# A causal convolution with softmax weights: the weights of four batches in one softmax per group instead of two

### What is the reference?

```python
def _attn_ref(x, weight_gen):            # x [4, 4224, 192], weight_gen [4, 4224, 8, 7], float32
    w = weight_gen - np.max(weight_gen, axis=-1, keepdims=True)
    w = np.exp(w)
    w = w / (np.sum(w, axis=-1, keepdims=True) + 1e-09)
    x_pad = np.concatenate([np.zeros((B, K - 1, D)), x], axis=1)
    x_unf = x_pad[:, idx, :].reshape(B, S, K, H, D // H)     # idx: 7 neighbours of each token
    return np.einsum('bshk,bskhg->bshg', w, x_unf).reshape(B, S, D)

def reference(...):
    x = _attn_ref(...)
    x = _moe_ref(x, ...)       # Fourier transform over tokens and channels, layer norm, MLP
    return _moe2_ref(x, ...)   # rotation by theta, two 4224 x 4224 token products, channel product
```

### What does the change do?

The weights of all four batches of a group lie in one tile and come on one semaphore. Each softmax step is one operation on 2 x 48 x 7 = 672 elements, once per group. `load_w` issues all four loads of the next group behind the first tap of the present group's first half. Maximum and subtraction of the next group stand in the first half of the present group on DVE, sum, reciprocal and product in the second. On ACT the exponential of the next group stands behind the copy `x1s` of the present group's first half, where it stood ahead of it.

```diff
-        win = [alloc(A, f"win{h}", [P, 48, K]) for h in range(2)]
+        win = alloc(A, "win", [P, 2, 48, K])
...
-            def load_w(g, h):
+            def load_w(g):
                 if g:
-                    sp.wait_ge(tap_ready, heads(g - 1, h) + 1)
-                for b in range(2):
-                    sp.dma_start(win[h][...], wgen_v[:, 2 * h + b, ds(3 * g, 3), :]).then_inc(g_in[h], 16)
+                    sp.wait_ge(tap_ready, heads(g - 1, 0) + 1)
+                for h in range(2):
+                    for b in range(2):
+                        sp.dma_start(win[:, h, ...], wgen_v[:, 2 * h + b, ds(3 * g, 3), :]).then_inc(g_in, 16)
...
             for g in range(1, NG):
-                load_w(g, 0)
+                load_w(g)
                 if g > 1:
                     store_x1(g - 2, 1)
                 load_x(g, 0)
-                load_w(g, 1)
                 store_x1(g - 1, 0)
                 load_x(g, 1)
...
-            def convolve(g, h, following):
-                ...
-                order = TAP_ORDER[h]
-                weigh(g, h, order[0])
-                soft(top_weight)
-                weigh(g, h, order[1])
-                dve.drain()
-                soft(shift)
-                weigh(g, h, order[2])
-                weigh(g, h, order[3])
-                soft(total)
-                weigh(g, h, order[4])
-                dve.drain()
-                soft(guard)
-                weigh(g, h, order[5])
-                dve.drain()
-                soft(inverse)
-                dve.drain()
-                soft(first_tap)
+            def convolve_first(g, more=True):
+                order = TAP_ORDER[0]                 # (1, 2, 6, 3, 4, 5)
+                weigh(g, 0, order[0])
+                weigh(g, 0, order[1])
+                if more:
+                    top_weight(g + 1)                # waits for all four loads
+                weigh(g, 0, order[2])
                 dve.drain()
+                if more:
+                    shift(g + 1)
+                for k in order[3:]:
+                    weigh(g, 0, k)
+                first_tap(g, 1)
+
+            def convolve_second(g):
+                order = TAP_ORDER[1]                 # (1, 5, 2, 6, 3, 4)
+                weigh(g, 1, order[0])
+                total(g + 1)                         # waits for the exponential
+                weigh(g, 1, order[1])
                 dve.drain()
+                guard(g + 1)
+                weigh(g, 1, order[2])
                 dve.drain()
+                inverse(g + 1)
+                for k in order[3:]:
+                    weigh(g, 1, k)
                 dve.drain()
+                norm(g + 1)
                 dve.drain()
+                first_tap(g + 1, 0)
...
             def step_a(g, first=False, more=True):
                 for h in range(2):
-                    if more:
-                        exps(g + 1, h)
                     evac_x(g, h)
+                    if more and not h:
+                        exps(g + 1)
                     if h:
                         evac_t(g, 0)
                     elif not first:
                         evac_t(g - 1, 1)
                     evac_a(g, h)
```

More of the change, by code:

```diff
@@ L181, in token_fourier_mixer @@
         x_in = [sem(f"x_in{h}") for h in range(2)]
-        g_in = [sem(f"g_in{h}") for h in range(2)]
+        g_in = sem("g_in")
         w_shift, w_exp = sem("w_shift"), sem("w_exp")
@@ L476, in soft_w @@
             return banks[:, 6 + h, 0:48 * K].rearrange("p (q k) -> p q k", k=K)
[L478 to L482, removed]
+        soft_all = banks[:, 6:8, 0:48 * K].rearrange("p h (q k) -> p h q k", k=K)
+        soft_max = banks[:, 6:8, 48 * K:48 * K + 48]
+        soft_sum = banks[:, 6:8, 48 * K + 48:48 * K + 96]
         def tap_w(h, k):
@@ L506, in _ @@
         def _(sp):
-            def load_w(g, h):
+            def load_w(g):
                 if g:
-                    sp.wait_ge(tap_ready, heads(g - 1, h) + 1)
-                for b in range(2):
-                    sp.dma_start(win[h][:, 24 * b:24 * b + 24, :].rearrange("p (j h) k -> p j (h k)", j=3),
-                                 wgen_v[:, 2 * h + b, ds(3 * g, 3), :]).then_inc(g_in[h], 16)
+                    sp.wait_ge(tap_ready, heads(g - 1, 0) + 1)
+                for h in range(2):
+                    for b in range(2):
+                        sp.dma_start(win[:, h, 24 * b:24 * b + 24, :].rearrange("p (j h) k -> p j (h k)", j=3),
+                                     wgen_v[:, 2 * h + b, ds(3 * g, 3), :]).then_inc(g_in, 16)
             def load_x(g, h):
@@ L528, in store_x1 @@
                 sp.dma_start(x1_tok[:, ds(3 * g, 3), BH * h:BH * h + BH], x1s[h][:]).then_inc(x1_out[h], 16)
+            load_w(0)
             for h in range(2):
-                load_w(0, h)
                 load_x(0, h)
@@ L810, in _, with top_weight, shift, total @@
             dve.memset(half_pi[:], float(np.pi / 2)).then_inc(s_halfpi, 1)
[L812 to L819, removed]
-                                  ALU.subtract).then_inc(w_shift, 1)
[L822 to L836, removed]
+            def top_weight(g):
+                dve.wait_ge(g_in, 64 * (g + 1))
+                dve.tensor_reduce(soft_max, win[:], AX_X, ALU.max)
+            def shift(g):
+                dve.tensor_tensor(win[:], win[:], soft_max.unsqueeze(3).broadcast_to([P, 2, 48, K]),
+                                  ALU.subtract).then_inc(w_shift, 1)
+            def total(g):
+                dve.wait_ge(w_exp, g + 1)
+                dve.reduce_sum(soft_sum, win[:], AX_X)
+            def guard(g):
+                dve.tensor_scalar(soft_sum, soft_sum, 1e-9, None, ALU.add)
+            def inverse(g):
+                dve.reciprocal(soft_sum, soft_sum)
+            def norm(g):
+                dve.tensor_tensor(soft_all, win[:], soft_sum.unsqueeze(3).broadcast_to([P, 2, 48, K]), ALU.mult)
             def weigh(g, h, k):
@@ L854, in first_tap @@
             def first_tap(g, h):
-                norm(g, h)
-                dve.drain()
                 dve.wait_ge(x_in[h], 16 * (g + 1))
                 weigh(g, h, 0)
-            def convolve(g, h, following):
-                def soft(step):
-                    if following:
-                        step(*following)
-                order = TAP_ORDER[h]
-                weigh(g, h, order[0])
-                soft(top_weight)
-                weigh(g, h, order[1])
-                dve.drain()
-                soft(shift)
-                weigh(g, h, order[2])
-                weigh(g, h, order[3])
-                soft(total)
-                weigh(g, h, order[4])
+            def convolve_first(g, more=True):
[5 more added lines that the diff above has]
+                weigh(g, 0, order[2])
+                dve.drain()
+                if more:
[3 more added lines that the diff above has]
+                first_tap(g, 1)
@@ L882, in convolve @@
                 dve.drain()
-                soft(first_tap)
-            for step in (top_weight, shift, total, guard, inverse, first_tap):
-                step(0, 0)
+                norm(g + 1)
                 dve.drain()
[L888 to L891, removed]
+                first_tap(g + 1, 0)
+            for step in (top_weight, shift, total, guard, inverse, norm):
+                step(0)
+                dve.drain()
@@ L892, in _ @@
+            first_tap(0, 0)
+            for g in range(2):
+                convolve_first(g)
+                convolve_second(g)
             with dve.Fori(2, NG - 1) as g:
-                convolve(g, 0, (g, 1))
-                convolve(g, 1, (g + 1, 0))
-            convolve(NG - 1, 0, (NG - 1, 1))
+                convolve_first(g)
+                convolve_second(g)
+            convolve_first(NG - 1, False)
             for k in TAP_ORDER[1][:5]:
@@ L1372, in _, with exps @@
         def _(act):
-            def exps(g, h):
-                act.wait_ge(w_shift, 2 * g + h + 1)
-                act.activation(win[h][:], win[h][:], ACT.Exp).then_inc(w_exp, 1)
+            def exps(g):
+                act.wait_ge(w_shift, g + 1)
+                act.activation(win[:], win[:], ACT.Exp).then_inc(w_exp, 1)
             def evac_x(g, h):
@@ L1411, in high_c @@
                 act.activation(hi, raw, ACT.Copy).then_inc(cwh_ready, 1)
-            exps(0, 0)
-            exps(0, 1)
+            exps(0)
             step_a(0, first=True)
```

### What does the profiler show before the change?

The page is one execution under the profiler, slowest core; times in us unless marked ns, Lnnn a source line. Parts: engine busy times, 40 slices in busy tenths (PEclk is TensorE's granted clock), DMA queues, the critical chain, the costliest instruction groups (busy, mean ns, idle before and its releaser), DMA issues.

```text
span 3081.0 us, 56282 instructions
## 1 busy us (share of the span) xinstructions
PE 3016.2 (98%) x17402; PEld 2851.7 (93%) x17402; DVE 2485.8 (81%) x4461; ACT 1350.3 (44%) x2669; POOL 1625.9 (53%) x1534
## 2 busy tenths in 40 slices
PE   6898999999999999999999999999999999999999
PEld 4666589988988999999999999999999999999999
DVE  8998778888878887878788787878878787887777
ACT  2233466676675333433343343333334343334444
POOL 7997146776775554545354454545545454553221
PEclk9999999999999999999999999999999999999999
DMA  7886923333333666656666666666656665565442
GB/s 273 284 292 203 323 95 127 103 128 114 114 129 134 230 241 225 228 203 237 222 225 230 216 228 216 235 219 222 234 215 225 219 240 216 216 234 174 138 153 68
DMA packets 213165, 618.40 MB, mean 201 GB/s; under 512 B 19963, under 2 KB 61227, under 8 KB 210923
## 3 DMA queue, kind: packets, MB, share of 16 engines
q1 hardware_dynamic: 202714, 593.84, 54.8%
q10 hardware_dynamic: 10298, 22.72, 2.1%
HBM read 399.75 MB, written 216.66 MB: 200 GB/s over the span
## 4 chain that ended last, share of the span: by engine, by line
PE 72%; DVE 12%; POOLq 6%; issue 3%; ACT 3%; DVEq 2%; POOL 1%; ACTq 1%; DMA 0%; SPq 0%
PE banks L1903 64%; POOLq L1251 6%; PE banks L1714 3%; DVE hl L945 3%; DVE angle L967 2%; ACT un L1528 2%; PE banks L1817 1%; DVE angle L964 1%; PE banks L1819 1%; POOL head L1249 1%; DVEq L966 1%; DVE stats L991 1%; DVE ur L950 1%; ACT zsc L1503 1%; DVE yr L950 1%
## 5 line engine op out<-in xcount | busy, mean ns | idle before, releaser
L1903 PE MATMUL banks<-zh,wh 128*128 128x384 f32 x3828 | 1286.7, 336 | 8.6 <-DVE rbuf L1047 4.7
L1903 PE MATMUL banks<-zh,wl 128*128 128x384 f32 x3828 | 1280.2, 334 | 0.0
L1903 PE MATMUL banks<-zl,wh 128*128 128x384 f32 x3828 | 1279.5, 334 | 0.0
L1047 DVE TENSOR_TENSOR rbuf<-rbuf,banks 128x384 f32<-128x384 f32 x1161 | 642.4, 553 | 298.5 <-PE banks L1903 262.1
L1903 PEld LDWEIGHTS banks<-zh,wh 128*128 128x128 f32 x3828 | 719.5, 188 | 10.6 <-DVE wl L979 5.6
L1903 PEld LDWEIGHTS banks<-zl,wh 128*128 128x128 f32 x3828 | 719.5, 188 | 0.0
L1903 PEld LDWEIGHTS banks<-zh,wl 128*128 128x128 f32 x3828 | 719.0, 188 | 0.0
L1288 POOL TENSOR_TENSOR wsum<-wraw 128x384 f32<-128x384 f32 x176 | 178.8, 1016 | 1014.3 <-DVE wl L979 888.3
L1514 ACT ACTIVATE wh<-wsum 128x384 fp32r<-128x384 f32 x704 | 370.9, 527 | 693.1 <-PE banks L1903 687.1
L1514 ACT ACTIVATE wh<-wraw 128x384 fp32r<-128x384 f32 x528 | 278.5, 528 | 500.0 <-PE banks L1903 500.0
L979 DVE TENSOR_TENSOR wl<-wsum,wh 128x384 fp32r<-128x384 f32 x664 | 450.6, 679 | 29.9 <-ACT wh L1514 2.8
(11 more groups left out here) (160 smaller groups left out, 4474.0 us busy)
## 6 DMA issues: line engine op xcount, KB each, us to landing
wraw<-w_pairs SPq DMA_DIRECT2D x176, 768.0 KB, 6.7
rbuf<-y_scr SPq DMA_DIRECT2D x175, 768.0 KB, 5.7
y_scr<-rbuf SPq DMA_DIRECT2D x159, 768.0 KB, 4.0
xin<-x_pad SPq DMA_DIRECT2D x22, 1728.0 KB, 7.8
z_scr<-zsc SPq DMA_DIRECT2D x33, 768.0 KB, 4.0
zraw<-z_scr SPq DMA_DIRECT2D x33, 768.0 KB, 7.4
x_scr<-x1s SPq DMA_DIRECT2D x22, 576.0 KB, 3.1
mbuf<-m_scr SPq DMA_DIRECT2D x33, 384.0 KB, 3.3
```

The costliest lines, as they stand in the source:

```text
L1047: dve.tensor_tensor(part, part, dst(k, i), ALU.add).then_inc(r_done, 1)
L1903: last = pe.matmul(dst, l[w][:, q, :], r[par][:, operand, q, :], start=starts and q == 0 and t == 0, stop=q == 2 and t == 2, skip_group_ch ...
```

### What were the times without the change?

| what | value |
|---|---|
| device time, median of 3 runs | 3081.81 us (3081.28 to 3086.97) |
| span of the profiled execution | 3081.0 us |
| busy over the span: PE, DVE, POOL, ACT | 98%, 81%, 53%, 44% |
| busy between 150 and 200 us (50 us): PE, DVE, POOL, ACT | 45.98, 44.72, 47.04, 15.17 us |
| share of time in which the DMA engines are busy, 150 to 200 us | 0.82 |
| first add of POOL, start | 11.49 us |
| first MEMSET of DVE that closes the stage, start | 287.61 us |

### What was predicted before the run?

The prediction took GpSimd to bound the convolution stage at 25.1 us per group, rising to about 37.5 us through two added waits. Nine groups give about 110 us, the opening some 8, less 3 to 6: 3192 us, range 3150 to 3216.

### What happened to the run time?

The kernel now needs 4.0% more time.

| kernel | median | range | runs |
|---|---|---|---|
| before, measured beside it | 3083.69 us | 3081.28 to 3086.97 | 4 |
| changed | 3207.46 us | 3204.83 to 3210.18 | 4 |

The ratio is 1.040, with a 95% interval of 1.0388 to 1.0413: the kernel became 124 us slower. It arises in the convolution. The first memset of VectorE that closes the stage starts at 411.49 us in the changed kernel and at 287.61 us before, 123.9 us apart. (The spans of these two executions lie 127.4 us apart, 3208.4 and 3081.0; the 3.5 us more are less than the 5 us by which executions of one kernel scatter.)

The account below looks back on a forecast made before the run.

Parts of the forecast that it names:

- GpSimd sets the period before: In the convolution stage GpSimd's nine adds of 2.63 us, nearly back to back, set 25.1 us per group.
- time saved on VectorE buys almost nothing: In the convolution, merged softmax steps save near 1 us per group on VectorE, which runs some 4 us ahead.
- the weights come about 7 us behind the first tap: In a group's first half, late weights delay tap 3 to near 11.4 us; first five adds end near 19.6, not 13.95.
- the exponential follows the copy: Behind copy x1s the softmax sum starts near 25.5 us; 12.4 us more until GpSimd begins again, period about 37.5.
- nine steady groups: In the convolution, nine groups with a period 12.4 us longer than before give about 110 us.
- the deduction: In the convolution, 3 to 6 us come off for groups with fewer loads ahead of the weights.
- the opening: The start of the convolution stage, before the steady groups, costs some 8 us more.
- nothing later gives the time back: After the convolution the loss stays whole, since the next stage waits for this one.
- strongest way to no slowdown: In the convolution VectorE keeps its lead, GpSimd still sets 25.1 us per group: about 3081 us; within 0.2% had chance 0.03.

### Why was the prediction right, and where its sizes were off?

The main cause of the measured slowdown is the order of the work around the softmax and not the softmax itself. Two waits came onto the path that sets the period of a group: VectorE waits for weights that are issued one tap before their use, and for an exponential that stands behind the copy of the sum that GpSimd and TensorE must first make. With the exponential put ahead of the copy alone the kernel took 3151.9 us, with maximum and subtraction moved behind the taps alone 3141.2 us, and with both, the merged softmax kept, 3095.4 us, against 3207.5 in the changed kernel and 3083.7 to 3085.6 in the kernel before. The two moves together give back 112 of the 124 us, and 56 and 66 alone. That 56 and 66 add up to nearly 112 is in part chance, as each move alone changed something besides its own wait: with the exponential ahead the wait for the weights grew from 5.3 to 9.6 us per group, and with maximum and subtraction late TensorE's part of the sum took 2.20 instead of 4.21 us.

The prediction was 3192 us in a range of 3150 to 3216, and 3207.5 were measured. Point by point:

- It said that GpSimd sets the period before and that time saved on VectorE buys almost nothing. The trace of the kernel before bears it out, with nine adds of 2.63 us and gaps of at most 0.22 us in a period of 25.1. Merging saves VectorE 0.95 us per group (twice 2.71 us of softmax operations before, 4.47 after), and none of it is seen at the end: with both moves the kernel was 9.7 us slower than the one before. A kernel in which merging adds no wait at all was not run; with both moves VectorE still waited 13.8 us for weights and 12.6 us for exponentials in eight groups. A step of 336 elements took 504 to 513 ns and one of 672 took 854 to 862, so the fixed part that merging saves is some 150 ns. The Trainium skill, "VectorE: DVE Perf Modes", section "The TRN2 errata — SBUF-src ops pay a fixed extra latency per instruction", gives (N + 151)/0.96 ns for a float32 addition of N elements per partition. An estimate by it is 857 ns at 672 elements, and the 854 and 862 ns of the subtraction and the product agree.
- It said that the weights come about 7 us behind the first tap and hold back tap 3, so that the first five adds end 19.6 us after their start instead of 13.95. In the group from 197.03 us on they came 6.3 us behind the first tap, which is 5.9 us behind the start of the adds, and the adds ended at 18.53. The mechanism was right, and the term 1.1 us too large.
- It said that the exponential follows the copy, with the sum of the softmax at 25.5 us and the next group 12.4 us later. The mechanism was right: measured were 24.8 and 12.6 us, and the period of that group was 37.4 us where 37.5 were forecast. But its own terms give more: 19.6 for the adds, 5.55 to the end of the copy and 0.75 for the exponential are 25.9 us, and with 12.4 behind them 38.3. That the forecast met the period within 0.1 us is luck: the slip of 0.8 us in the addition nearly made good the 1.1 us by which the adds were put too long.
- It said that nine steady groups cost about 110 us, less 3 to 6 us for groups with fewer loads ahead of the weights. From the first add of group 1 to that of group 10 (groups counted from 0) it was 336.6 us after and 225.8 before: 110.8 us. Only one group, the first of the nine, was shorter than the others, 35.6 us instead of about 37.6, so the deduction was too large. With a period of 38.3 us nine groups would have been forecast at about 119 us; the 110 owe their fit to the same luck.
- It gave the opening 8 us, without a sum behind the figure. This is the term that was mis-sized most: it cost 13.4 us (first add of group 1 at 48.69 instead of 35.32 us). The longer first softmax took 1.6 us of it, as the first add of all came at 13.05 instead of 11.49 us. Then the two waits of every later group stood in it too: the four loads of the second group's weights were issued at 13.39 us, behind those of the constants, and VectorE waited 7.44 us for them and 5.48 us for the exponential.
- Its terms add up to 3194 to 3197 us (3081.8 and 110 and 8, less 3 to 6), where it wrote 3192; 3207.5 were measured. The missing part is the opening, 5.4 us, and the deduction, 1 to 4 us; the rest lies in rounding and in the scatter between executions.
- It said that nothing later gives the time back. The stage ended 123.9 us later and the medians lie 123.8 us apart.

Its strongest way to no slowdown, weights and exponential early enough for VectorE to keep its lead, is what the kernel with both moves does. At 3095.4 us it comes within 10 us of the kernel before, so the way was real, and the program order of the changed kernel closes it.

### What carries over to other kernels?

When two small operations are merged into one, ask first when the merged one can start and who waits for it: it needs the last of its inputs and is due at the first of its uses. Where an engine runs ahead of the one that sets the pace, as VectorE did here (its taps were written 1.5 to 4.9 us before GpSimd's adds of them began, in the group from 135.68 us on of the kernel before), a wait placed on the product of the slower engine takes the lead away. The wait for the exponential, 9.5 us of VectorE's time, then stood on the path in every group. And a load that is due soon should be issued ahead of large ones that are not: moving 1024 KB behind the weights gave back 18 us here.

### What did the runs show that was not expected?

- A shorter period made one wait longer. With the exponential ahead of the copy the weights landed in 9.6 instead of 5.4 us. Two stores of 576 KB each had come into the same burst of transfers, and its rate was nearly the same (330 and 312 GB/s). This cause is read from the traces; that bytes ahead of the weights hold them back was shown by moving the Fourier loads behind them, which brought the landing down to 3.0 us. Of the 92 us that were expected of the move 56 were measured.
- Waits on other engines also cost clock. The sum on TensorE between the adds and the exponential took 4.21 us at a granted clock of 0.50 after 6.38 us of idleness and 2.20 us at 1.00 after 2.31 us. In the changed kernel this stands on the path, some 2 us per group; they were won back when only the wait for the weights was taken out, which gave 66 us where 47 were expected. In the kernel before, some groups had the lower clock too (0.50 from 149.7 to 153.6 us, after 3.37 us of idleness), but their periods were the same 25.1 us as those of groups in which the sum took 2.20 us: VectorE's lead hid it.
